# One VectorE operation for mask, scale and row extreme in a windowed attention with two MLPs

## The edit

For each of the two tiles of a step, one VectorE operation reads the 224 scores from PSUM and the mask from SBUF, writes (score + mask) x -1/8 into `e_sb` in SBUF, and keeps the minimum over the row, seeded with 1e9, as the bias. It stands in place of the mask's matmul into the score bank, the row maxima of both tiles, and their scaling. The exponent reads `e_sb` in place of PSUM, with scale -1, and overwrites it. The score bank is released to TensorE by this operation and no longer by the exponent, and ScalarE can begin the first tile's exponent before the second tile's operation is done. The operation on VectorE now also waits until the transposes of pair i-4 have read `e_sb`. On every engine the loops over the middle batches are written out; the order of the work in them stays.

```diff
-                due(pe, exp_ok, b, PAIRS, i - 1)
+                due(pe, bias_ok, b, 2 * PAIRS, 2 * (i - 1))
                 bank = s_ps[i % 2]
-                mm(bank[:, :], identb[:, :], maskb[:, u, :], True, False)
                 for j in range(2):
                     t = 2 * u + j
                     for part in (k_hi, k_lo):
...
-                                  q_st[h % 4][:, P * t:P * (t + 1)], keys, False, j == 1 and part is k_lo)
+                                  q_st[h % 4][:, P * t:P * (t + 1)], keys, j == 0 and part is k_hi, j == 1 and part is k_lo)
...
             def row_max(b, i, between=None):

                 due(dve, s_ok, b, PAIRS, i + 1)
-                v.tensor_reduce(nmax[:, i % 4, :], s_ps[i % 2][:, :].rearrange("p (t c) -> p t c", t=2)[:, :, JUNK:],
-                                AX.X, ALU.max, negate=True).then_inc(max_ok, 1)
+                due(dve, t_ok, b, TU, tu(b, i - 4) + 1)
+                for j in range(2):
+                    cols = slice(256 * j + JUNK, 256 * (j + 1))
+                    v.tensor_tensor_reduce(e_sb[i % 4][:, cols], s_ps[i % 2][:, cols], maskb[:, i % 2, cols],
+                                           -D ** -0.5, -MASKED, ALU.add, ALU.min,
+                                           nbias[:, i % 4, j:j + 1]).then_inc(bias_ok, 1)
                 if between:
                     between()
-                due(dve, max_ok, b, PAIRS, i + 1)
-                v.tensor_scalar_mul(nbias[:, i % 4, :], nmax[:, i % 4, :], D ** -0.5).then_inc(bias_ok, 1)
...
             def exponents(b, i):
-                due(act, bias_ok, b, PAIRS, i + 1)
-                due(act, t_ok, b, TU, tu(b, i - 4) + 1)
                 for j in range(2):
+                    due(act, bias_ok, b, 2 * PAIRS, 2 * i + j + 1)
                     last = nc.scalar.activation(e_sb[i % 4][:, 256 * j + JUNK:256 * (j + 1)],
-                                                s_ps[i % 2][:, 256 * j + JUNK:256 * (j + 1)], ACT.Exp,
-                                                bias=nbias[:, i % 4, j:j + 1], scale=D ** -0.5)
+                                                e_sb[i % 4][:, 256 * j + JUNK:256 * (j + 1)], ACT.Exp,
+                                                bias=nbias[:, i % 4, j:j + 1], scale=-1.0)
                 last.then_inc(exp_ok, 1)
...
-            with dve.Fori(1, BATCH - 1) as b:
+            for b in range(1, BATCH - 1):
                 for i in range(PAIRS):
                     step_a(b, i, True)
```

More of the change, by code:

```diff
@@ L113, in attention_mlp @@
         p_lo = [sb(a, f"p_lo{r}", [P, 512], f16) for r in range(4)]
-        nmax = sb(a, "nmax", [P, 4, 2], f32)
         nbias = sb(a, "nbias", [P, 4, 2], f32)
@@ L165, in attention_mlp @@
         gs_ok = sem("gs_ok")
-        max_ok = sem("max_ok")
         bias_ok = sem("bias_ok")
@@ L262, in v_end_of @@
             if at is not None:
-                return 0, V_HALF * (at - b) + V_HALF + hh // 2 + 1
+                return (0, V_HALF * (at - b) + V_HALF + hh // 2 + 1) if hh % 2 else (1, V_HALF * (at - b) - V_HALF + hh // 2 + 1)
             return (0, V_HALF + h // 2 + 1) if h % 2 else (1, h // 2 + 1 - V_HALF)
@@ L364, in _ @@
             batch_a(0, False)
-            with sp.Fori(1, BATCH - 1) as b:
+            for b in range(1, BATCH - 1):
                 batch_a(b, False)
@@ L568, in _ @@
                 step_a(0, i, True)
-            with pe.Fori(1, BATCH - 1) as b:
+            for b in range(1, BATCH - 1):
                 for i in range(PAIRS):
@@ L663, in _ @@
                 step_c(0, s, True)
-            with pe.Fori(1, BATCH) as b:
+            for b in range(1, BATCH):
                 for s in range(2 * FT2):
@@ L921, in _ @@
                 step_c(0, s, True)
-            with dve.Fori(1, BATCH) as b:
+            for b in range(1, BATCH):
                 for s in range(2 * FT2):
@@ L997, in _ @@
                 step_a(0, i, True)
-            with act.Fori(1, BATCH - 1) as b:
+            for b in range(1, BATCH - 1):
                 for i in range(PAIRS):
@@ L1160, in _ @@
                 head_lo(0, h + 3)
-            with pool.Fori(1, BATCH - 1) as b:
+            for b in range(1, BATCH - 1):
                 for h in range(HEADS):
```

## The program it belongs to

```python
k_all = np.concatenate([k_g, k_l], axis=2)
s_g = scale * np.matmul(q_g, k_all.transpose(0, 1, 3, 2))     # 32 global queries see all keys
out_g = np.matmul(sm(s_g), v_all)
s_ll = scale * np.matmul(q_l, k_l.transpose(0, 1, 3, 2))      # scale = 1 / sqrt(64)
mask = np.abs(pos[:, None] - pos[None, :]) <= window          # window = 32
s_ll = np.where(mask, s_ll, -1000000000.0)
s_lg = scale * np.matmul(q_l, k_g.transpose(0, 1, 3, 2))
a_l = sm(np.concatenate([s_lg, s_ll], axis=-1))               # exp(s - max) / (sum + 1e-9)
out_l = np.matmul(a_l, np.concatenate([v_g, v_l], axis=2))
...
x = x + np.maximum(layer_norm(x) @ w_ch1, 0.0) @ w_ch2
h = np.maximum(x @ w_in, 0.0)
out = (h * sigmoid(conv(h)) @ w_out)
```

## Where the time went without the edit

| | |
|---|---|
| time, median of 3 runs | 852.5 us (851.92 to 853.62) |
| the profiled execution's span | 850.0 us |
| TensorE matmul busy over the span | 780.7 us (92%) |
| VectorE busy | 453.1 us (53%) |
| ScalarE busy | 325.6 us (38%) |
| GpSimd busy | 312.7 us (37%) |
| chain that ended last | TensorE 61%, VectorE 16%, issue 10%, GpSimd 5%, DMA 3% |

### Profiler output for the unedited kernel

One profiled execution on the slowest core, in us unless ns is written; L12 is line 12 of the kernel. 1 busy time (PEld: TensorE's weight loads), 2 busy tenths in 40 slices (PEclk: granted clock), 3 DMA queues, 4 the chain that ended last, 5 costly groups with the idle time before them and its releaser, 6 DMA issues.

```text
span 850.0 us, 19793 instructions
## 1 busy us (share of the span) xinstructions
PE 780.7 (92%) x7592; PEld 760.8 (90%) x7592; DVE 453.1 (53%) x929; ACT 325.6 (38%) x790; POOL 312.7 (37%) x281
## 2 busy tenths in 40 slices
PE   3778788878879999999999999999999999999997
PEld 2677777877779999999999999999999999999997
DVE  4799999999722321233212332211216777777774
ACT  4577776766335112111111111111333344444443
POOL 4767877867547401100011000110452343344332
PEclk9899999999889999999999999999999999999999
DMA  9866766570277123401314014010521111111100
GB/s 243 178 146 162 173 161 165 154 181 30 59 239 238 59 75 104 133 1 32 99 56 131 0 47 136 23 57 1 187 91 53 54 28 53 54 53 30 50 26 27
DMA packets 68208, 80.54 MB, mean 95 GB/s; under 512 B 14000, under 2 KB 54576, under 8 KB 68144
## 3 DMA queue, kind: packets, MB, share of 16 engines
q1 hardware_dynamic: 68144, 79.68, 33.6%
HBM read 57.36 MB, written 22.30 MB: 94 GB/s over the span
## 4 chain that ended last, share of the span: by engine, by line
PE 61%; DVE 16%; issue 10%; POOL 5%; DMA 3%; SPq 3%; ACT 2%; POOLq 0%; DVEq 0%; ACTq 0%
PE y_ps L464 27%; PE u_ps L464 26%; POOL h_lo L1213 4%; PE o_ps L464 3%; DVE p_lo L724 3%; DVE v_res L695 3%; DVE nmax L708 2%; DVE nbias L713 2%; DMA w_raw<-in_wall 1%; DVE v_end L702 1%; POOL x_lo L1191 1%; PE s_ps L464 1%; PE lx_ps L582 1%; DVE ln_nT L912 1%; PE ln_ps L584 1%
## 5 line engine op out<-in xcount | busy, mean ns | idle before, releaser
L464 PE MATMUL y_ps<-h_hi,w_hi 128*128 128x272 f32 x768 | 222.8, 290 | 7.5 <-POOL h_lo L1213 4.6
L464 PE MATMUL u_ps<-x_hi,w_hi 128*128 128x272 f32 (+1 forms) x768 | 224.3, 292 | 2.8 <-DVE x_lo L854 2.8
L464 PE MATMUL u_ps<-x_lo,w_hi 128*128 128x272 f32 (+1 forms) x768 | 222.9, 290 | 0.0
L464 PE MATMUL u_ps<-x_hi,w_lo 128*128 128x272 f32 (+1 forms) x768 | 222.9, 290 | 0.0
L464 PE MATMUL y_ps<-h_hi,w_lo 128*128 128x272 f32 x768 | 221.7, 289 | 0.0
L464 PE MATMUL y_ps<-h_lo,w_hi 128*128 128x272 f32 x768 | 221.3, 288 | 0.0
L860 DVE SCALAR_TENSOR_TENSOR h_lo<-u_ps,h_hi 128x272 fp32r<-128x272 f32 x128 | 56.5, 442 | 305.7 <-ACT h_hi L1046 305.7
L1046 ACT ACTIVATE h_hi<-u_ps 128x272 fp32r<-128x272 f32 x128 | 50.9, 398 | 295.1 <-PE u_ps L464 295.0
L464 PEld LDWEIGHTS y_ps<-h_hi,w_hi 128*128 128x128 f32 x768 | 144.8, 189 | 10.2 <-POOL h_lo L1213 6.9
L464 PEld LDWEIGHTS u_ps<-x_hi,w_hi 128*128 128x128 f32 x768 | 145.9, 190 | 2.9 <-DVE x_lo L854 2.9
L464 PEld LDWEIGHTS u_ps<-x_lo,w_hi 128*128 128x128 f32 x768 | 146.2, 190 | 0.0
(11 more groups left out here) (86 smaller groups left out, 1440.8 us busy)
## 6 DMA issues: line engine op xcount, KB each, us to landing
kq_raw<-in_kqT SPq DMA_DIRECT2D x64, 280.0 KB, 5.4
w_raw<-in_wall SPq DMA_DIRECT2D x24, 512.0 KB, 4.7
v_raw<-in_vx SPq DMA_DIRECT2D x32, 260.0 KB, 5.7
c_raw<-y_cols SPq DMA_DIRECT2D x8, 548.0 KB, 4.1
c_res<-x_cols SPq DMA_DIRECT2D x8, 544.0 KB, 5.9
y_cols<-y_sb SPq DMA_DIRECT2D x8, 544.0 KB, 5.2
out_T<-y_sb SPq DMA_DIRECT2D x8, 544.0 KB, 3.4
x_rows<-x_loc SPq DMA_DIRECT2D x32, 128.0 KB, 1.8
```

The costliest lines, as they stand in the source:

```text
L464: return nc.tensor.matmul(out, lhsT, rhs, start=start, stop=stop, **kw)
```

## A guess before measuring

VectorE was taken to bound the attention stage: 54 pairs x 0.30 us gave 16 us, less some 3 us returned, 13 us in sum. The forecast was 839.5 us, between 830 and 852, with 0.83 for faster.

## On the chip

Change in run time: -2.5%.

The changed kernel took 833.3 us (median of 4 runs, 830.2 to 838.2), the kernel before 853.1 us beside it. The ratio is 0.975, with a 95% interval of 0.9723 to 0.9777: 2.5% faster, 19.7 us by the medians.

The account below looks back on a forecast made before the run.

Parts of the forecast that it names:

- VectorE is the limit of the attention stage: Attention stage, 75 to 175 us: VectorE busy 23.3 to 24.4 of every 25 us, a pair taking about 3.1 us.
- The fused operation costs about 0.82 us a pair: VectorE, attention stage: two 224-column operations cost 0.82 us a pair, replacing 1.12 us, so VectorE gains 0.30 us.
- the 0.03 us put on top for the minimum: VectorE's 224-column operation: about 380 ns from neighbouring rows, estimated at 410 ns with something for the running minimum.
- the splitting of the values will inherit part of it, 3 us: VectorE's value residues, 1019 ns, may inherit part of the scaling's 507 ns, mostly waiting; 3 us of the gain returns.
- The mask matmul's 0.4 us a pair: TensorE, attention stage: the mask matmul, 406 ns a pair, leaves, but TensorE waits for VectorE anyway.
- Only the 54 pairs after 50 us gain: Attention stage: loads decide from 25 to 50 us, DMA at 0.95; about 54 of 64 pairs run later and gain.
- The later stages move along unchanged: Stages after attention: bound by matmuls, they move along unchanged.
- The loops written out are worth nothing: Written-out loops: priced at nothing.
- the 16 us of the prediction: Attention stage after 50 us: 54 pairs x 0.30 us of VectorE time gained, 16 us before any returns.

## Afterwards

### Why the prediction was right, and where its terms were off

The cause of the gain is the removed scaling. On two numbers a row it held VectorE, the limit of the attention stage, for 0.54 us in the mean, of which its own work is 0.17 us (the shortest of 64) and the rest a wait for GpSimd: in 45 of 64 cases it took over 250 ns, and each of these ended 22 to 29 ns after an operation of GpSimd's that had been running. With that operation alone taken out of the kernel before, the time fell from 855.5 to 830.8 us (ratio 0.9715), as much as with the whole change (0.975). With it put back into the changed kernel, where nothing waited for it, the time was 860.7 us (1.0071). Written as two operations of one column each, it took 0.15 us each, never waited, and gave 0.9827 (0.9773 to 0.9882).

1. *VectorE is the limit of the attention stage, where a pair of query tiles takes about 3.1 us.* Right. The pair took 3.10 us by the starts of one operation 28 pairs apart, and 2.75 us after the change. (The 47 bias operations in 150 us that the prediction counted give 3.2 us; its 3.1 us is the 25 us of eight pairs.) The gain is bounded, though: the 16 later of the 28 pairs took 2.76 us with the scaling as two one-column operations, 2.73 us without any scaling and 2.71 us in the changed kernel, so VectorE is no longer the only limit there.

2. *The fused operation costs about 0.82 us a pair.* Too much. The work on 224 columns took 380 ns, as read off the neighbouring rows, but the 0.03 us put on top for the minimum does not add: work and read-out overlap with the next operation, both tiles were done in 0.70 us, and VectorE's next operation began 0.62 us after the start. (The row for 512 columns, 641 ns, mixes two sizes; 512 columns alone took 682 ns, and the line through it gives 387 ns for 224.) Against 1.12 us for maxima and scaling the pair's own gain was 0.42 us or more, and 0.30 us was predicted; 0.35 us came through, 3.10 less 2.75. The fused operations are hardly cheaper than the row maxima that they stand for (0.62 us, and 0.65 us from the maxima's start at 102.99 us to that of the scaling at 103.64 us); what they do is to make the scaling needless.

3. *The scaling is mostly a wait for GpSimd, and the splitting of the values will inherit part of it, 3 us.* The first half was right and could be seen before: 0.17 us at the least, 1.66 us at the most, and the same operation on one column always 0.15 us. The second half was wrong: one of the two splitting operations rose by 4.2 us in all (30.2 to 34.4), the other fell by 5.1 us (25.0 to 19.9), so VectorE as a whole inherited nothing. GpSimd's own busy time rose by 4.1 us (312.7 to 316.8), off the limit. The Trainium skill, "SBUF — State Buffer", section "Who interferes with whom", says that a VectorE operation that uses both of its SBUF ports for one input waits for GpSimd's running instruction, and so does one with two SBUF inputs where GpSimd's reads SBUF, while one with a single SBUF input outside those modes does not. The traces agree: the two-column scaling waited up to 1.66 us, the splits with two SBUF inputs took 0.66 to 1.75 us after the change, and the fused operation, with one input in PSUM, took 366 to 392 ns in all 128 cases. By the Trainium skill, "VectorE: DVE Perf Modes", section "Mode 2×_2P — use both read ports for one tensor", that mode requires SBUF, and an outermost dimension longer than one that is even, or odd and equal for source and destination. Two columns meet this; one column has no dimension longer than one. The traces have 143 to 157 ns for the one-column form, 128 times, and 169 to 1664 ns for two columns; the mode itself no view shows, so that it is the reason is inferred.

4. *The mask matmul's 0.4 us a pair lies off the limit and is worth nothing.* Right: with it put back into the changed kernel, the kernel took 830.2 us (0.9701). In 16 pairs without a standstill of TensorE a pair then took 2.74 us, and 2.71 us in the changed kernel.

5. *Only the 54 pairs after 50 us gain, since loads decide before.* Nearly. VectorE began the eleventh pair at 49.1 us before and at 47.2 us after, so 1.9 us were gained ahead of 50 us, though the DMA engines were busy 0.95 of the stretch from 25 to 50 us. The 53 pairs after it gained 15.7 us (the last pair began at 217.3 and 199.8 us), against the 16 us of the prediction.

6. *The later stages move along unchanged.* Nearly. From the start of the last bias to the first matmul of the MLP it was 18.6 us before and 15.4 us after, and 1.5 us of these 3.2 us is the last scaling's own wait for GpSimd (1.66 less 0.17 us). Of the rest no cause was shown. From that matmul to the end 0.7 us more were gained.

7. *The loops written out are worth nothing.* Nearly: alone they gave 0.9975 (0.9952 to 0.9997), about 2 us (4 us at the most by the interval), and the fused operation with fourteen of the fifteen loops kept gave 0.9697.

The sum was 13 us, the measured gain 19.7 us (21.5 us between the two profiled executions). The direction, the engine and the range were right. Against the 21.5 us the sum lacked the 3 us that were given back and nobody took, the 1.9 us ahead of 50 us, and the 3.2 and 0.7 us behind the last bias. The 16 us for the pairs after 50 us came out at 15.7 us, and that is in part luck, since two errors cancel in it: where the pipeline ran steadily the pair gained 0.35 us and not 0.30 us, and near the end of the attention stage the gain was smaller, 2.2 us in the last 18 pairs. There TensorE stood still for 3.25 us, in which nothing that the profile shows was waited for. That this took most of what the last pairs lack (4.1 us of 6.3) fits the kernel with the mask matmul put back, which has no such long standstill in that stretch and took 50.5 us for it and not 53.8, but no run isolates it.

### What to carry to other kernels

Where VectorE is the limit and GpSimd works beside it, look at the spread of durations of its smallest operations, not only at the mean: an operation on two numbers a row whose shortest case is 0.17 us and whose longest is 1.66 us is waiting, and a form that doesn't wait (one column, an input in PSUM, or the scaling folded into another operation) is worth more than a shorter main operation. Before a new operation is written, take the suspected one away and measure: here one scaling left out gave what the whole change gave (0.9715 and 0.975), and two one-column operations in its place most of it (0.9827). The gain also ends where VectorE alone no longer sets the pace: the last 0.2 us a pair taken off it (two one-column operations, and no scaling at all) brought only 0.03 us.

### What the runs showed of the hardware

- VectorE's scaling of two columns, both in SBUF, waited for GpSimd's running operation in 45 of 64 cases (up to 1.66 us, ending 22 to 29 ns behind it); the same scaling of one column never did in 128 cases (143 to 157 ns), nor did the fused operation with its scores in PSUM and the mask in SBUF (366 to 392 ns in 128 cases).
- The exponent of 224 columns took 447 ns (median) from PSUM before and 481 ns from SBUF, in place, after; it is off the limit here. Two things changed at once, the source's memory and that the result overwrites it, so the cause isn't settled.
- TensorE stood still in the middle of a row of value products, with nothing that the profile shows it to wait for: 3.25 us in the changed kernel, while the DMA engines were busy all the time, and in the 2 us from 166 us on the granted clock was 0.55, nearly the 1.2 GHz level. The windows of the changed kernel:

```profile
core 0: us, PE busy (x) PEld busy (x) DVE busy (x) ACT busy (x) POOL busy (x), PEclk, DMA share, GB/s
...
162.00:164.00 2.00, 0.00 (x0) 0.00 (x0) 0.88 (x2) 0.00 (x0) 1.85 (x2) 1.00 0.99 224
164.00:166.00 2.00, 1.34 (x23) 1.29 (x24) 0.00 (x0) 0.00 (x0) 0.25 (x1) 1.00 1.07 204
166.00:168.00 2.00, 2.00 (x44) 1.84 (x43) 1.46 (x6) 1.37 (x3) 0.00 (x0) 0.55 0.66 156
```

It happened at 162 us too in the changed kernel with fourteen of the fifteen hardware loops kept (2.39 us), and in the kernel before with the scaling alone removed (1.97 us), at 166 us with the scaling as two one-column operations (2.80 us), and in the changed kernel with the mask matmul put back at 98 us (1.99 us). So the written-out loops aren't needed for it. The kernel before has no such standstill above 0.7 us, with its loops or with them written out. In the five cases named here loads had filled the DMA engines (share 0.96 to 1.08 during the standstill). That the instructions of TensorE came late behind those loads is a guess that no run tested.
